# Attention numerators with head dimensions on partitions, and division of 576-column rows on VectorE

**Profile.** The page is one execution under the profiler, slowest core; times in us unless marked ns, Lnnn a source line. Parts: engine busy times, 40 slices in busy tenths (PEclk is TensorE's granted clock), DMA queues, the critical chain, the costliest instruction groups (busy, mean ns, idle before and its releaser), DMA issues.

```text
span 973.9 us, 15493 instructions
## 1 busy us (share of the span) xinstructions
PE 965.3 (99%) x6210; PEld 917.1 (94%) x6210; DVE 533.9 (55%) x705; ACT 407.4 (42%) x541; POOL 89.5 (9%) x68
## 2 busy tenths in 40 slices
PE   8999999999999999999999999999999999999998
PEld 8999999999999999999999999999999999999997
DVE  5666776657776643446444576756634245433332
ACT  4344445545444542325333264545543234333322
POOL 2222276530000000000000000000000000000000
PEclk9999999999999999999999999999999999999999
DMA  5222222372857583535445236585875563536411
GB/s 158 82 75 57 70 81 81 102 284 87 311 232 274 211 342 138 233 144 213 174 183 208 116 141 220 223 298 205 318 281 199 222 234 131 230 143 279 152 54 66
DMA packets 45605, 176.59 MB, mean 181 GB/s; under 512 B 23408, under 2 KB 23536, under 8 KB 33264
## 3 DMA queue, kind: packets, MB, share of 16 engines
q1 hardware_dynamic: 45408, 175.65, 48.2%
q10 hardware_dynamic: 144, 0.20, 0.1%
HBM read 124.98 MB, written 50.86 MB: 181 GB/s over the span
## 4 chain that ended last, share of the span: by engine, by line
PE 93%; DVE 4%; ACT 2%; issue 1%; DMA 0%; DVEq 0%; ACTq 0%
PE out_ps L1107 39%; PE up_ps L1080 34%; PE qn_ps L1041 6%; PE kv_ps L1012 6%; PE proj_ps L980 5%; PE qn_ps L1028 2%; PE kv_ps L1015 1%; PE qn_ps L1050 1%; ACT g_hi L568 1%; DVE g_lo L856 1%; DVE w_ring L831 0%; DMA qk_raw<-qk 0%; DVE d_ring L841 0%; ACT t_up L556 0%; DVE t_up L865 0%
## 5 line engine op out<-in xcount | busy, mean ns | idle before, releaser
L1107 PE MATMUL out_ps<-g_hi,d_ring 128*128 128x512 f32 (+1 forms) x1536 | 381.7, 336 | 0.0
L1080 PE MATMUL up_ps<-xo_hi,w_ring 128*128 128x384 f32 x1344 | 374.0, 335 | 1.6 <-DVE h_up L878 0.8
L1107 PEld LDWEIGHTS out_ps<-g_hi,d_ring 128*128 128x128 f32 x1536 | 273.1, 189 | 30.0
L1107 PE MATMUL out_ps<-g_lo,d_ring 128*128 128x512 f32 (+1 forms) x768 | 257.7, 336 | 0.0
L1080 PEld LDWEIGHTS up_ps<-xo_hi,w_ring 128*128 128x128 f32 x1344 | 247.4, 188 | 3.6 <-issue 3.5
L1080 PE MATMUL up_ps<-xo_lo,w_ring 128*128 128x384 f32 x672 | 225.6, 336 | 0.0
L1107 PEld LDWEIGHTS out_ps<-g_lo,d_ring 128*128 128x128 f32 x768 | 145.0, 189 | 15.4
L575 ACT ACTIVATE taps<-up_ps 128x384 f32<-128x384 f32 x144 | 70.6, 490 | 193.3 <-PE up_ps L1080 193.1
L1080 PEld LDWEIGHTS up_ps<-xo_lo,w_ring 128*128 128x128 f32 x672 | 126.2, 188 | 0.0
L856 DVE TENSOR_TENSOR g_lo<-t_up,g_hi 128x1536 fp32r<-128x1536 f32 x48 | 84.4, 1759 | 49.8 <-ACT g_hi L568 49.8
L883 DVE TENSOR_TENSOR h_up<-taps,up_ps 128x384 f32<-128x384 f32 x48 | 26.6, 553 | 116.5 <-PE up_ps L1080 116.5
(11 more groups left out here) (91 smaller groups left out, 913.7 us busy)
## 6 DMA issues: line engine op xcount, KB each, us to landing
w_ring<-up_split SPq DMA_DIRECT2D x32, 1792.0 KB, 7.8
d_ring<-down_split SPq DMA_DIRECT2D x32, 1024.0 KB, 7.8
up_split<-w_ring SPq DMA_DIRECT2D x16, 1792.0 KB, 6.7
down_split<-d_ring SPq DMA_DIRECT2D x16, 1024.0 KB, 8.9
qk_raw<-qk SPq DMA_DIRECT2D x32, 320.0 KB, 3.9
w_raw<-w_up SPq DMA_DIRECT2D x16, 512.0 KB, 8.8
d_raw<-w_down SPq DMA_DIRECT2D x16, 512.0 KB, 6.9
v_ones<-v SPq DMA_DIRECT2D x16, 320.0 KB, 3.6
```

The source lines that it names most:

```text
L1080: last = nc.tensor.matmul(up_ps[:, bank, 0:HALF], w_ring[:, q % RING, s, cols], o[:, b, k, :], start=(first and m == 0), stop=(m == 5), sk ...
L1107: last = nc.tensor.matmul(out_ps[:, at:at + piece.stop - piece.start], d_ring[:, q % RING, s, r, cols], g[:, q % 2, r, piece], start=(i == ...
```

**Timings so far.**

| | before |
|---|---|
| time, median of three | 975.75 us |
| profiled execution: its time, its span | 975.73 us, 973.9 us |
| busy over the span: TensorE, VectorE, ScalarE, GpSimd | 965.3, 533.9, 407.4, 89.5 us |
| stretch of 24 to 200 us (the loop): TensorE, VectorE, ScalarE busy | 175.79, 120.20, 80.10 us |
| granted TensorE clock, in every slice and in that stretch | 9 tenths or more; 1.00 |
| TensorE waits in that stretch | 0.2 us, once, for `qT_phi` |
| numerators at L1041, whole span | 66.5 us busy, 576 instructions |

**Reference program.**

```python
# q, k, v: (4, 8, 576, 64); w_phi: (64, 128)
def phi(x):
    proj = np.einsum('bhsd,df->bhsf', x, w_phi)
    proj = proj - np.max(np.abs(proj), axis=-1, keepdims=True)
    return np.concatenate([np.exp(proj), np.exp(-proj)], axis=-1)
q_p, k_p = (phi(q), phi(k))
kv = np.einsum('bhsf,bhsd->bhfd', k_p, v)
z = np.sum(k_p, axis=2)
num = np.einsum('bhsf,bhfd->bhsd', q_p, kv)
den = np.einsum('bhsf,bhf->bhs', q_p, z)[..., None] + 1e-06
x = num / den            # then transposed to (2304, 512)
# layer 1: x = elu(x @ w_in) @ w_out;  layer 2: h = x @ w_in2, x = (h * relu6(h + 3) / 6) @ w_out2
```

**Change tried.** The sums over keys are kept as four 64-column blocks per sign, the two outer ones the key-value sums and the two inner ones the sum of key features, broadcast 64 times. They become the stationary operand, and 288 query columns move, so that a head's numerators lie on one half of the partitions and 64 copies of its denominator on the other. VectorE adds the epsilon, takes the reciprocal of 64 x 576 elements, multiplies, and writes `xT` itself. The transposes of the quotients, their tile, and the ScalarE copies are gone; the second head's numerators use the banks of the query transposes. After the loop, the two divisions of the last pair each stand behind one or two more VectorE operations than before. The host lays the second head's rows out so that its columns are contiguous.

```diff
-            kv = sb("kv", [P, 2, 2, kv_cols])
-            den = sb("den", [P, 2, tiles + 1])
-            x_rows = sb("x_rows", [P, tiles + 1, 2, head_dim])
+            kv = sb("kv", [P, 2, 4, head_dim])
+            den = sb("den", [P, seq])
...
-        num_ps = qn_ps[:, 2 * BANK:4 * BANK].rearrange("p (h n) -> p h n", h=2)
+        num_ps = (qn_ps[:, 2 * BANK:4 * BANK], qT_ps)
+        n_half = seq // 2
...
+        def nums(h):
+
+            return num_ps[h].rearrange("p (a n) -> p a n", a=2)[:, :, 0:n_half]
+
+        def dens():
+            return den[:, :].rearrange("p (a n) -> p a n", a=2)
+
+        def rows_of(h):
+            return slice(h * head_dim, (h + 1) * head_dim)
...
             def normalise(p, h):
 
                 n = 2 * p + h + 1
-                nums = num_ps[:, h, 0:tiles * kv_cols].rearrange("p (t c) -> p t c", c=kv_cols)
-                tails = ((slice(0, tail), tiles * kv_cols), (slice(tail, P), (tiles + 1) * kv_cols))
+                at = (p % k_tiles) * n_tok + (p // k_tiles) * seq
+                rows = rows_of(h)
                 dve.wait_ge(num_ok, n)
-                if h == 0:
-                    for rows, at in tails:
-                        nc.vector.tensor_scalar(den[rows, 0, tiles:tiles + 1],
-                                                num_ps[rows, 0, at + head_dim:at + kv_cols], DEN_EPS, None, ALU.add)
-                nc.vector.tensor_scalar(den[:, h, 0:tiles], nums[:, :, head_dim], DEN_EPS, None, ALU.add
+                nc.vector.tensor_scalar(dens()[rows, :, :], nums(h)[rows_of(1 - h), :, :], DEN_EPS, None, ALU.add
                                         ).then_inc(den_ok, 1)
                 dve.wait_ge(den_ok, n)
-                some = slice(0, tiles + 1 - h)
-                nc.vector.reciprocal(den[:, h, some], den[:, h, some]).then_inc(rden_ok, 1)
+                nc.vector.reciprocal(den[rows, :], den[rows, :]).then_inc(rden_ok, 1)
                 dve.wait_ge(rden_ok, n)
-                if h == 0:
-                    for of, (rows, at) in enumerate(tails):
-                        nc.vector.tensor_tensor(x_rows[0:tail, tiles, of, :], num_ps[rows, 0, at:at + head_dim],
-                                                den[rows, 0, tiles:tiles + 1].to_broadcast([tail, head_dim]),
-                                                ALU.mult)
-                nc.vector.tensor_tensor(x_rows[:, 0:tiles, h, :], nums[:, :, 0:head_dim],
-                                        den[:, h, 0:tiles].unsqueeze(2).to_broadcast([P, tiles, head_dim]),
-                                        ALU.mult).then_inc(x_rows_ok, 1)
+                nc.vector.tensor_tensor(xT[rows, bass.ds(at, seq)].rearrange("p (a n) -> p a n", a=2), nums(h)[rows, :, :],
+                                        dens()[rows, :, :], ALU.mult).then_inc(xT_ok, 1)
...
             def keep_kv(p):
...
-                nc.vector.tensor_copy(kv[:, :, :, :].rearrange("p a b c -> p (a b c)"),
-                                      kv_ps[:, 0:4 * kv_cols]).then_inc(kv_sb_ok, 1)
+                sums = kv_ps[:, 0:4 * kv_cols].rearrange("p (s h c) -> p s h c", s=2, h=2)
+                nc.vector.tensor_copy(kv[:, :, 0::3, :], sums[:, :, :, 0:head_dim]).then_inc(kv_sb_ok, 1)
+                nc.vector.tensor_copy(kv[:, :, 1:3, :], sums[:, :, :, head_dim:kv_cols].to_broadcast([P, 2, 2, head_dim])
+                                      ).then_inc(kv_sb_ok, 1)
...
             keep_c22(0)
+            d_low(0)
             normalise(last_pair, 0)
-            d_low(0)
             keep_c12(0)
             clip(0)
-            normalise(last_pair, 1)
             keep_c11(1)
             activate(0)
+            normalise(last_pair, 1)
...
             def numerators(p, h):
...
-                for t in range(tiles + 1 - h):
-                    heads = slice(h, h + 1) if t < tiles else slice(0, 2)
-                    at = h * (tiles + 1) + t
-                    cols = slice(t * kv_cols, (t + heads.stop - heads.start) * kv_cols)
+                for half in range(2):
+                    at = h * seq + half * n_half
                     for sign in range(2):
-                        last = nc.tensor.matmul(num_ps[:, h, cols], qT_phi[:, sign, at * P:(at + 1) * P],
-                                                kv[:, sign, heads, :].rearrange("p h c -> p (h c)"),
-                                                start=(sign == 0), stop=(sign == 1))
+                        last = nc.tensor.matmul(nums(h)[:, half, :], kv[:, sign, 2 * h:2 * h + 2, :].rearrange("p a c -> p (a c)"),
+                                                qT_phi[:, sign, at:at + n_half], start=(sign == 0), stop=(sign == 1))
                 last.then_inc(num_ok, 1)
...
                 if first:
                     warm_up(WARM_UP)
-                else:
-                    transpose_x(p - 1)
                 key_values(p, 0)
```

More of the change, by code:

```diff
@@ L206, in build @@
         rden_ok = sem("rden_ok")
-        x_rows_ok = sem("x_rows_ok")
         kv_sb_ok = sem("kv_sb_ok")
-        xT_ps_ok = sem("xT_ps_ok")
         xT_ok = sem("xT_ok")
@@ L413, in first_x_sums @@
             def first_x_sums():
-                pool.wait_ge(xT_ok, 2 * k_tiles)
+                pool.wait_ge(xT_ok, 2 * 2 * k_tiles)
                 add = nc.gpsimd.tensor_tensor
@@ L504, in q_features @@
                 last.then_inc(qT_phi_ok, 1)
[L506 to L509, removed]
             def xo_split(x, k):
@@ L516, in xo_split @@
                 else:
-                    act.wait_ge(xT_ok, k_tiles * 2 if x == 0 else n_pairs)
+                    act.wait_ge(xT_ok, 2 * k_tiles * 2 if x == 0 else 2 * n_pairs)
                 if k in (T2, T1, T3, T4):
@@ L606, in _ @@
                 k_features(p)
-                keep_xT(p - 1)
                 q_features(p, 0)
@@ L630, in _ @@
             k_features(last_pair)
-            keep_xT(last_pair - 1)
             w_split(2, 0)
@@ L646, in _ @@
             keep_c21(1)
-            keep_xT(last_pair)
             w_split(3, 0)
@@ L703, in _ @@
             nc.vector.memset(v_ones[0:tail, 2 * tiles + 1, head_dim:kv_cols], 0.0).then_inc(pads_ok, 1)
-            nc.vector.memset(x_rows[tail:P, tiles, :, :], 0.0).then_inc(pads_ok, 1)
             def split_hi(p, w):
@@ L801, in x_sums @@
                 else:
-                    dve.wait_ge(xT_ok, n_pairs)
+                    dve.wait_ge(xT_ok, 2 * n_pairs)
                 if x > 1:
@@ L1006, in key_values @@
                     if used(p):
-                        pe.wait_ge(kv_sb_ok, p)
+                        pe.wait_ge(kv_sb_ok, 2 * p)
                 pe.wait_ge(k_phi_ok, 2 * p + sign + 1)
@@ L1023, in transpose_q @@
                     if used(p):
-                        pe.wait_ge(xT_ok, p)
+                        pe.wait_ge(xT_ok, 2 * p)
                 else:
@@ L1031, in numerators @@
             def numerators(p, h):
-                pe.wait_ge(qT_phi_ok, 2 * p + h + 1)
+                pe.wait_ge(qT_phi_ok, 2 * p + 2 if h else 2 * p + 1)
                 if h == 0:
-                    pe.wait_ge(kv_sb_ok, p + 1)
-                for t in range(tiles + 1 - h):
-                    heads = slice(h, h + 1) if t < tiles else slice(0, 2)
-                    at = h * (tiles + 1) + t
-                    cols = slice(t * kv_cols, (t + heads.stop - heads.start) * kv_cols)
+                    pe.wait_ge(kv_sb_ok, 2 * (p + 1))
+                for half in range(2):
+                    at = h * seq + half * n_half
                     for sign in range(2):
-                        last = nc.tensor.matmul(num_ps[:, h, cols], qT_phi[:, sign, at * P:(at + 1) * P],
-                                                kv[:, sign, heads, :].rearrange("p h c -> p (h c)"),
-                                                start=(sign == 0), stop=(sign == 1))
+                        last = nc.tensor.matmul(nums(h)[:, half, :], kv[:, sign, 2 * h:2 * h + 2, :].rearrange("p a c -> p (a c)"),
+                                                qT_phi[:, sign, at:at + n_half], start=(sign == 0), stop=(sign == 1))
                 last.then_inc(num_ok, 1)
[L1046 to L1052, removed]
             def pair(p, first=False, final=False):
@@ L1095, in down @@
                     if x == 0:
-                        pe.wait_ge(xT_ok, n_pairs)
+                        pe.wait_ge(xT_ok, 2 * n_pairs)
                     elif k < 2:
@@ L1166, in _ @@
             pe.wait_ge(w_bd_ok, 1)
-            pe.wait_ge(pads_ok, 5)
+            pe.wait_ge(pads_ok, 4)
             pe.wait_ge(ident_ok, 2)
@@ L1190, in _ @@
             up_seventh(1)
-            transpose_x(last_pair)
             up_fourth(1)
@@ L1226 @@
     rows = np.zeros((pairs, 2, head_dim, 2, full + P), np.float32)
-    rows[..., :full] = kq[..., :full]
+    rows[:, 0, ..., :full] = kq[:, 0, ..., :full]
+    rows[:, 1, ..., :full] = kq[:, 1, ..., tail:]
     vr = v.reshape(pairs, 2, seq, head_dim)
```

(8 more changed lines are left out.)

**Estimate beforehand.** VectorE was to bound the loop: 8.4 us more a round, 126 us over 15 rounds, plus 8 for the last pair, gives 1110 us; 20 for lower clock and dearer reciprocal makes 1130 us, range 1095 to 1175.

**Effect.** Slower: a run takes 14.3% more time than it did.

The kernel after takes 1115.81 us (median of four, 1115.37 to 1116.13) against 975.76 us: ratio 1.1435, interval 1.1415 to 1.1454. The profiled execution has a span of 1114.0 us against 973.9.

A forecast was written before the change was run, and what follows sets the result against it.

The forecast's parts named there:

- VectorE becomes the bound: In the loop over head pairs, VectorE replaces TensorE as the bound; a round takes 21.4 us, 8.4 more than before.
- The price of the reciprocal: On VectorE, each 576-column reciprocal takes 5 to 6 us, at 8.3 to 10 ns an element.
- The rival: Reciprocal streams at 1.04 ns an element: round about 12.9 us, kernel near 970 us; no own chance, faster overall 0.05.
- The way over TensorE: In each round VectorE waits 2.5 us for TensorE's transposes and next projection, from first weight load to next reduction.
- a lower clock and a dearer reciprocal: 20 us added to the total; a clock falling to 1.2 GHz alone would add up to 37 us over the rounds.
- 9 were forecast: In the loop, TensorE would idle some 9 us a round, so its granted clock might fall.
- its fifteenth round of 8.4 us: The loop's added 8.4 us a round was counted over 15 rounds, 126 us in all.
- 8 for the last pair: After the loop, the last pair's normalisations precede sums TensorE needs; 8 of 10.6 us added there were counted.
- TensorE's shorter work only counts while TensorE is the bound: In the loop, removing five transposes, about 0.5 us a pair, and some of 4.1 us of numerators helps only if TensorE bounds.
- the short passes: VectorE's other work in a round: reduction and subtraction 2.7 us; split, second reduction and subtraction 3.2 us.

**Why the prediction was right.**

- **Main cause.** The kernel lost 140 us, and the main cause is the reciprocal: VectorE now takes it of 64 x 576 elements for each head, 3.75 us each, 32 in all, in a loop that VectorE and TensorE pass in turns. With the reciprocal alone replaced by a multiplication of the same tile the kernel took 987.3 us: 128.5 of the 140 us were gone. The lengths themselves make 32 x (3.75 - 0.57) = 102 us of that (0.57 us is the mean of the multiplication); the other 26 us are close to the 24.8 us that TensorE's clock was worth, measured by itself below.

- **"VectorE becomes the bound."** The prediction put VectorE's round in the place of TensorE's. Right, with a correction: no engine is full. VectorE is busy 141.6 of the 176 us between 24 and 200 us, TensorE 117.8. What repeats is a chain in time: reduction and subtraction 2.8 us, two divisions 11.2, split, reduction and subtraction 3.4, then 4.3 us on TensorE. That is 21.7 us; the measured round is 21.8, where the prediction had 21.4 and the kernel before 13.0.

- **The price of the reciprocal was too high.** Predicted were 5 to 6 us, at 8.3 to 10 ns a column, from a step of 10 ns between 4 and 5 elements; measured 3.75 us, or (3747 - 191) / 571 = 6.2 ns a column. The lower price went by eight times 1.04 ns a column, which no run shows. Two divisions take 11.2 us (218.03 to 229.25), not 13.0. The direction of that reading, a slope several times that of the other operations, was right; one step between two means of some 185 ns could not give its size. The rival, a reciprocal that streams at 1.04 ns a column like the other operations, is refuted. The Trainium skill, page "VectorE: DVE Perf Modes", section "First, the fixed hardware budget", says that the reciprocal is an iterated division "with a repeat count of 8". It gives no time, and no row shows the repeats; at 1.04 ns for each of eight a column would take 8.3 ns, an estimate, and the measured 6.2 ns, six times 1.04, decides.

- **TensorE's clock cost more than was put in, and it offset the last one.** The way over TensorE was put at 2.5 us a round, as at full clock, and 20 us were added at the end for a lower clock and a dearer reciprocal together. TensorE idles 7.0 us in the round shown (9 were forecast) and then runs its transposes and projection at a granted clock of 0.55, in 4.3 us. With 26 idle products put into that gap the clock stayed at 1.00 and the kernel took 1091.0 us: the clock was worth 24.8 us, 1.8 us a round. The Trainium skill, page "TensorE: Matmul & The Clock Gate", section "HAM oscillation — how this bites in real kernels", describes a loop that waits for a DMA in each turn and starts each turn cold; here the wait is for VectorE, and the trace agrees, with 0.55 after the gap and 1.00 before it.

- **The end of the attention was right in sum.** From the reduction of pair 15 to the end 16.7 us were lost. The prediction had 16.4 there: its fifteenth round of 8.4 us, since only 14 rounds lie before that reduction, and 8 for the last pair. The last loop round has two divisions of its own before the first feed-forward product (6.2 us of waiting), and the last pair's two delay the sums `h_up` (2.7 and 2.3 us among others). Without the reciprocal this stretch took 773.4 us, within a microsecond of the 772.8 before.

- **"TensorE's shorter work only counts while TensorE is the bound."** Borne out as far as tested: with the reciprocal replaced by the multiplication, TensorE still waited 13.2 us for VectorE, in 14 rounds, and a round took 13.75 us, so that the five transposes that TensorE no longer does brought nothing. The 11.6 us of loss that remained there aren't shown to be a cost of the change: the multiplications alone took 16.4 us in those rounds. Nor are the numerators much shorter: their weight loads take 3.7 us in 16 records of 288 columns, where 36 of 65 took 4.1.

- **What else was ruled out.** With one 128 x 576 reciprocal for both heads in the loop the kernel took 1071.9 us and that reciprocal 3.75 us: half as many reciprocals gave 43.9 us back, so the cost is per column and instruction, not per element. With the first head's division moved behind the second subtraction it took 1101.0 us: the wait moved from the projection (3.3 us) to the numerators (2.7 us). Each of these two was timed once.

So the forecast, 1130 us against 1115.8, is right by its mechanism: a turn-taking round ruled by the two divisions. That its round of 21.4 us lies so near the measured 21.8 is in part luck: the two divisions were priced 1.8 us too high, the way over TensorE 1.8 us too low. What put the total 14 us too high is the 20 us added for a lower clock and a dearer reciprocal: the clock did cost 24.8 us, but the two divisions were some 27 us cheaper than in the sum (1.8 us in 15 rounds). The 8 us left between these lie in small terms, such as 0.3 us a round of the short passes (6.2 against 5.9).

**What to carry to other kernels.**

Before a per-row scalar is replicated along columns to save work elsewhere, price the slowest operation on it by columns: here 5 and 4 columns became 576 at 6.2 ns each, while making them cost VectorE only one more copy of 0.41 us a pair. If the replicated form is wanted, let one instruction span all partitions, as its time does not change. When a change stretches a loop over two engines that wait for each other, add to the sum what TensorE loses in clock when its turn comes after a gap: here 1.8 us a round, after gaps of 7 us.

**What the runs showed of the hardware.**

- The reciprocal's time does not depend on the partitions: 3747 ns for 64 x 576, 3753 ns for 128 x 576.
- The multiplication by 1.0 of 64 x 576 elements within SBUF, put in for the reciprocal, took 0.45 or 0.46 us in 26 of 32 places and 0.69 to 1.51 us in six. All six began while a GpSimd operation ran, and five of them ended 0.30 to 0.32 us after it (at 201.28 us: 1.02 us long, with GpSimd busy until 202.00); the others began while GpSimd idled, two of them just before it started (176.34 and 217.26 us). A reciprocal that began beside GpSimd took 3.75 us as all others did (218.83 us, GpSimd busy from 215.79 to 219.38). That the multiplication waits for GpSimd fits these times; no run was made to test it.
